# First 256 tokens of an attention and two-MoE kernel: x rounded in two steps, dense layers from slot 23, weight pieces by thirds

## The edit

The dense layers of the first batch's chunk 0 are planned from slot 23 instead of 25. The columns of x that they read are rounded in two steps: three of the four blocks of 128 features at slot 20, the fourth at slot 23. In the first batch's slots up to 23, the copy of the attention output (ScalarE) and its scaling (GpSimd) come before the threshold step and the subtraction of the same slot. The weight pieces are ordered by thirds of the 1536 columns, each third with its eight pieces of both matrices together, and TensorE waits for one third at a time. The pieces are staged in the output weights' buffer (`wo`) instead of that of the hidden layer (`hT`), and the first loads of the output weights wait until all pieces are split.

```diff
-A_FIRST = 25
+A_FIRST = 23
...
-        stage_w = hT[:, :, :].rearrange("p k c -> p (k c)")
+        stage_w = wo[:, :, :, :].rearrange("p j k n -> p (j k n)")
...
+        def piece_of(w):
+            return w // KD % 2, w % KD, w // (2 * KD)
...
+        TURN_END = [BEGIN[u + 1] - 1 for u in range(PAIRS)]
         X_SLOT = (BEGIN[PAIRS] + LAG_X, LAG_X - 1)
+        ROUND_FIRST = (TURN_END[2] + LAG_V + 3, TURN_END[3] + LAG_V + 2)
+        def x_count(batch, c):
+            return 2 * batch + c + 2
...
# load_wo, SyncE
                 if i >= 0:
                     made(sp, ("y", i // KD % 2, i % KD), i // KD // 2 + 1)
+                else:
+                    sp.wait_ge(w_low, PIECES)
...
# GpSimd
+            def lower_first_x(step):
+                of = (slice(0, PAIRS - 1), slice(PAIRS - 1, PAIRS))[step]
+                pool.wait_ge(x_high, step + 1)
+                pool.tensor_tensor(x_lo[:, of, 0:SIZES[0]], xT[:, of, 0:SIZES[0]],
+                                   x_hi[:, of, 0:SIZES[0]].bitcast(F32), ALU.subtract).then_inc(x_low, 1)
...
                 for s in range(SLOTS):
+                    early = g == 0 and s <= ROUND_FIRST[1]
+                    if early:
+                        scale_x(spread_at(g, s))
+                    if g == 0 and s in ROUND_FIRST:
+                        lower_first_x(ROUND_FIRST.index(s))
                     mask(stage(g, s, LAG_EXP))
...
                     widen(stage(g, s, LAG_V))
-                    scale_x(spread_at(g, s))
+                    if not early:
+                        scale_x(spread_at(g, s))
                     hidden(dense_units(g, s))
-                    if s == X_SLOT[0] and g < B:
-                        lower_x(2 * g, 0)
+                    if s == X_SLOT[0] and 0 < g < B:
+                        lower_x(g, 0)
...
# ScalarE
+            def round_first_x(step):
+                of = (slice(0, PAIRS - 1), slice(PAIRS - 1, PAIRS))[step]
+                act.wait_ge(x_copied, (NX_FIRST * (PAIRS - 1) // PAIRS, NX_FIRST)[step])
+                act.copy(x_hi[:, of, 0:SIZES[0]], xT[:, of, 0:SIZES[0]]).then_inc(x_high, 1)
...
+                    if early:
+                        copy_out(spread_at(g, s))
+                    if g == 0 and s in ROUND_FIRST:
+                        round_first_x(ROUND_FIRST.index(s))
                     w = s - FIRST_SPLIT if g == 0 else -1
...
-                    if s == X_SLOT[0] and g < B:
+                    if s == X_SLOT[0] and 0 < g < B:
                         round_x(g, 0)
...
# TensorE, dense
+                    if kind == "a" and chunk == 0 and c == 0 and u * P % PIECE == 0:
+                        pe.wait_ge(w_low, (u * P // PIECE + 1) * 2 * KD)
                     if kind == "a" and u == 0:
                         if g == 0:
-                            pe.wait_ge(w_low, PIECES)
                             pe.wait_ge(wg_in, 16)
-                        pe.wait_ge(x_low, 2 * chunk + c + 1)
+                        pe.wait_ge(x_low, x_count(chunk, c))
```

More of the change, by code:

```diff
@@ L546, in load_piece @@
                     sp.wait_ge(w_low, w - STAGES + 1)
-                src, kk, c = (w_a, w_b)[w // (3 * KD)], w // 3 % KD, w % 3
+                which, kk, c = piece_of(w)
                 sp.dma_start(stage_w[:, w % STAGES * PIECE:(w % STAGES + 1) * PIECE],
-                             src[kk * P:(kk + 1) * P, c * PIECE:(c + 1) * PIECE]).then_inc(piece_in[w % STAGES], 16)
+                             (w_a, w_b)[which][kk * P:(kk + 1) * P, c * PIECE:(c + 1) * PIECE]).then_inc(piece_in[w % STAGES], 16)
             def load_wo(batch, c, d):
@@ L611, in batch @@
                     if g == B and s == 10:
-                        sp.wait_ge(x_high, 2 * B)
-                        sp.wait_ge(x_low, 2 * B)
+                        sp.wait_ge(x_high, x_count(B - 1, 1))
+                        sp.wait_ge(x_low, x_count(B - 1, 1))
                         load_expert(0)
@@ L698, in hidden, with lower_x @@
                                            ALU.mult).then_inc(mlp_hidden, 1)
-            def lower_x(chunk, c):
-                pool.wait_ge(x_high, chunk + 1)
+            def lower_x(batch, c):
+                pool.wait_ge(x_high, x_count(batch, c))
                 pool.tensor_tensor(x_lo[:, :, 0:SIZES[c]], xT[:, :, FROM[c]:FROM[c] + SIZES[c]],
                                    x_hi[:, :, 0:SIZES[c]].bitcast(F32), ALU.subtract).then_inc(x_low, 1)
+            def lower_first_x(step):
[3 more added lines that the diff above has]
+                                   x_hi[:, of, 0:SIZES[0]].bitcast(F32), ALU.subtract).then_inc(x_low, 1)
             def routing_tables():
-                pool.wait_ge(x_high, 2 * B)
-                pool.wait_ge(x_low, 2 * B)
+                pool.wait_ge(x_high, x_count(B - 1, 1))
+                pool.wait_ge(x_low, x_count(B - 1, 1))
                 pool.iota(rank8[:, :], pattern=[[-1, E]], base=E, channel_multiplier=0,
@@ L734, in batch @@
                         pool.wait_ge(w_high, w + 1)
-                        at = w % 3 * PIECE
-                        pool.tensor_tensor(w_lo[:, w // (3 * KD), w // 3 % KD, at:at + PIECE],
+                        which, kk, c = piece_of(w)
+                        at = slice(c * PIECE, (c + 1) * PIECE)
+                        pool.tensor_tensor(w_lo[:, which, kk, at],
                                            stage_w[:, w % STAGES * PIECE:(w % STAGES + 1) * PIECE],
-                                           w_hi[:, w // (3 * KD), w // 3 % KD, at:at + PIECE].bitcast(F32),
+                                           w_hi[:, which, kk, at].bitcast(F32),
                                            ALU.subtract).then_inc(w_low, 1)
@@ L743, in batch @@
                     widen(stage(g, s, LAG_V))
-                    scale_x(spread_at(g, s))
+                    if not early:
+                        scale_x(spread_at(g, s))
                     hidden(dense_units(g, s))
-                    if s == X_SLOT[0] and g < B:
-                        lower_x(2 * g, 0)
+                    if s == X_SLOT[0] and 0 < g < B:
+                        lower_x(g, 0)
                     if s == X_SLOT[1] and g > 0:
-                        lower_x(2 * g - 1, 1)
+                        lower_x(g - 1, 1)
                     if s == X_SLOT[1] and g == B:
@@ L1097, in round_x, with copy_out @@
                 act.copy(x_hi[:, :, 0:SIZES[c]], xT[:, :, FROM[c]:FROM[c] + SIZES[c]]).then_inc(x_high, 1)
+            def round_first_x(step):
+                of = (slice(0, PAIRS - 1), slice(PAIRS - 1, PAIRS))[step]
+                act.wait_ge(x_copied, (NX_FIRST * (PAIRS - 1) // PAIRS, NX_FIRST)[step])
+                act.copy(x_hi[:, of, 0:SIZES[0]], xT[:, of, 0:SIZES[0]]).then_inc(x_high, 1)
+            def copy_out(got):
+                if not got:
+                    return
+                hf, m, n = got
+                turn, slot = turn_no(hf, m), (turn_no(hf, m) - 1) % 2
+                at = slot * 2 * P
+                act.wait_ge(rec_spread, turn)
+                if turn > 2:
+                    act.wait_ge(x_copied, turn - 2)
+                if TILE[m] == MIXED:
+                    act.copy(ox[:, slot, :].rearrange("p (h c) -> p h c", h=2)[:, :, 0:REST],
+                             oB[:, at:at + 2 * P].rearrange("p (h c) -> p h c", h=2)[:, :, 0:REST]
+                             ).then_inc(o_copied, 1)
+                else:
+                    act.copy(ox[:, slot, :], oB[:, at:at + 2 * P]).then_inc(o_copied, 1)
             def batch(g):
                 for s in range(SLOTS):
+                    early = g == 0 and s <= ROUND_FIRST[1]
                     got = stage(g, s, 0)
@@ L1109, in batch @@
                                  sB[:, :, 0:CH]).then_inc(scores_copied, 1)
+                    if early:
+                        copy_out(spread_at(g, s))
+                    if g == 0 and s in ROUND_FIRST:
+                        round_first_x(ROUND_FIRST.index(s))
                     w = s - FIRST_SPLIT if g == 0 else -1
                     if 0 <= w < PIECES:
-                        at = w % 3 * PIECE
+                        which, kk, c = piece_of(w)
                         act.wait_ge(piece_in[w % STAGES], 16 * (w // STAGES + 1))
-                        act.copy(w_hi[:, w // (3 * KD), w // 3 % KD, at:at + PIECE],
+                        act.copy(w_hi[:, which, kk, c * PIECE:(c + 1) * PIECE],
                                  stage_w[:, w % STAGES * PIECE:(w % STAGES + 1) * PIECE]).then_inc(w_high, 1)
```

## The computation

```python
# 4 batches, 8 heads, 576 positions, head size 64; the result is 2304 tokens x 512
scores = scale * np.matmul(q, k.transpose(0, 1, 3, 2))
kth = np.partition(scores, -32, axis=-1)[..., -32:-31]       # keep the 32 largest of a row
attn = softmax(np.where(scores >= kth, scores, -1e9))
x = (attn @ v), tokens x 512
a = x @ w_a; b = x @ w_b                                      # 512 -> 1536
x = (a * b) @ w_out                                           # 1536 -> 512
# then each token goes through the best of 8 experts: relu(x @ w1[e]) @ w2[e], times its gate
```

## Where the time went without the edit

| | us |
|---|---|
| median of 3 executions | 1259.23 (1258.39 to 1263.57) |
| the profiled execution, its own time | 1260.39 |
| its span in the profile | 1258.5 |
| TensorE (PE) busy | 1180.3 (94%) |
| VectorE (DVE) busy | 909.9 (72%) |
| ScalarE (ACT) busy | 746.3 (59%) |
| GpSimd (POOL) busy | 679.3 (54%) |

### Its profile

How to read it: one execution, slowest core, us unless ns; L and a number is a source line. 1 busy time by engine, 2 the same in 40 slices (tenths; PEclk the granted TensorE clock), 3 DMA queues, 4 the chain that set the end, 5 groups by cost and what they waited for, 6 DMA issues and landing times.

```text
span 1258.5 us, 23865 instructions
## 1 busy us (share of the span) xinstructions
PE 1180.3 (94%) x8168; PEld 1050.9 (84%) x8168; DVE 909.9 (72%) x1998; ACT 746.3 (59%) x1579; POOL 679.3 (54%) x714
## 2 busy tenths in 40 slices
PE   4666899999999999999999999999999999998998
PEld 2555789999799899889999979989877888887886
DVE  7999999999899998998999989600652553335500
ACT  5877788766788777777777667622113343433342
POOL 3766765544556545555654444521115766676833
PEclk9877899999999999999999999999979999999999
DMA  5321212311331321131131131052245145554100
GB/s 135 79 79 51 74 25 59 105 33 25 79 92 29 99 61 28 46 102 39 48 105 33 26 91 53 6 161 91 61 169 184 49 147 181 178 179 153 49 10 12
DMA packets 151284, 101.44 MB, mean 81 GB/s; under 512 B 81597, under 2 KB 130749, under 8 KB 151168
## 3 DMA queue, kind: packets, MB, share of 16 engines
q1 hardware_dynamic: 143664, 83.71, 22.9%
q0 software_dynamic: 4000, 11.28, 2.5%
q10 hardware_dynamic: 3504, 4.93, 1.1%
HBM read 90.46 MB, written 11.27 MB: 81 GB/s over the span
## 4 chain that ended last, share of the span: by engine, by line
PE 84%; DVE 12%; issue 1%; ACT 1%; POOL 0%; DMA 0%; POOLq 0%; SPq 0%; ACTq 0%; DVEq 0%
PE mB L1296 23%; PE mB L1309 15%; PE sB L1528 7%; PE mB L1528 7%; PE oB L1373 6%; PE sB L1348 6%; PE tB L1408 5%; DVE top L850 5%; DVE work L862 4%; PE mB L1533 3%; PE sB L1533 3%; PE tB L1568 2%; PE oB L1393 1%; PE mB L1319 1%; PE tB L1250 1%
## 5 line engine op out<-in xcount | busy, mean ns | idle before, releaser
L850 DVE MAX8 top<-work 128x8 f32<-128x576 f32 x432 | 304.3, 746 | 0.0
L662 POOL TENSOR_TENSOR score<-score,under 128x576 f32<-128x576 f32 x144 | 185.3, 1287 | 153.6 <-ACT under L1125 151.2
L1296 PE MATMUL mB<-x_hi,w_hi 128*128 128x256 f32 (+1 forms) x768 | 236.0, 307 | 4.8 <-POOL x_lo L703 2.5
L1296 PE MATMUL mB<-x_hi,w_lo 128*128 128x256 f32 (+1 forms) x768 | 228.5, 297 | 0.0
L1296 PE MATMUL mB<-x_lo,w_hi 128*128 128x256 f32 (+1 forms) x768 | 228.4, 297 | 0.0
L862 DVE MATCH_REPLACE8 work<-top,work 128x576 f32<-128x576 f32 x288 | 211.9, 744 | 0.0
L1309 PE MATMUL mB<-hT,wo 128*128 128x256 f32 (+1 forms) x768 | 195.2, 406 | 0.0
L1309 PEld LDWEIGHTS mB<-hT,wo 128*128 128x128 f32 x768 | 142.0, 190 | 35.1
L895 DVE CAST e_hi<-e_raw 128x4096 fp32r<-128x4096 f32 x16 | 47.9, 2992 | 162.9 <-SPq L635 115.3
L1296 PEld LDWEIGHTS mB<-x_hi,w_hi 128*128 128x128 f32 x768 | 147.0, 191 | 5.2 <-issue 2.7
L1296 PEld LDWEIGHTS mB<-x_lo,w_hi 128*128 128x128 f32 x768 | 147.2, 192 | 0.0
(11 more groups left out here) (181 smaller groups left out, 2419.5 us busy)
## 6 DMA issues: line engine op xcount, KB each, us to landing
e_raw<-in_moe_w_dram SPq DMA_DIRECT2D x16, 2048.0 KB, 12.4
wo<-in_moe_w_out_dram SPq DMA_DIRECT2D x32, 768.0 KB, 4.8
vsb<-in_v_dram SPq DMA_DIRECT2D x64, 128.0 KB, 2.5
qraw<-in_q_dram SPq DMA_DIRECT2D x63, 64.0 KB, 2.1
kraw<-in_k_dram SPq DMA_DIRECT2D x31, 128.0 KB, 2.5
rows_dram<-yrow ACTq DMA_DIRECT2D x15, 256.0 KB, 2.0
hT<-in_moe_w_a_dram SPq DMA_DIRECT2D x12, 256.0 KB, 3.2
hT<-in_moe_w_b_dram SPq DMA_DIRECT2D x12, 256.0 KB, 2.9
```

What stands on the lines that cost most here:

```text
L662: pool.tensor_tensor(score[:, m % RING, 0:S], score[:, m % RING, 0:S], under[:, :], ALU.subtract).then_inc(masked, 1)
L850: ins = dve.max(best8, src)
L1296: ins = pe.matmul(bank[:, 0:size], ww[:, w, kk, at], x[:, kk, 0:size], start=n == 0, stop=n == 3 * KD - 1)
```

## Measured

About level: a run takes 0.31% less time than it did.

| | before | after |
|---|---|---|
| median, us | 1262.34 (20 executions, 1258.39 to 1265.67) | 1257.89 (20 executions, 1255.64 to 1259.97) |
| ratio after / before | | 0.9969, 95% interval 0.996 to 0.9977 |
| profiled execution, own time | 1260.39 | 1257.12 |
| its span | 1258.5 | 1255.0 |
| TensorE / VectorE busy | 1180.3 / 909.9 | 1175.6 / 912.0 |

The median of before is here that of 20 executions, so it differs from the 1259.23 us of three above.

What follows compares the result with a forecast made beforehand. The prediction took VectorE to set the pace up to 150 us and TensorE to have no idle time from about 180 us. Of 5 us moved, 4 us were counted as kept: 1259.2 - 4 = 1255.2 us, range 1250.5 to 1260.

Steps and rivals of the forecast that it cites:

- VectorE bounds the stage up to 150 us, and TensorE's lead is carried to the end: Up to 150 us VectorE sets the pace; TensorE, without idle time from about 180 us, carries its lead to the end.
- 5.0 us of dense work move into slots 23 and 24: Dense work spread over 22 slots instead of 20 puts about 5.0 us into slots 23 and 24, where TensorE idled.
- The clock rises earlier, which "roughly pays": An earlier clock rise shortens attention matmuls of slots 24 and 25, roughly paying for slow dense matmuls; no separate size.
- Hiding x's rounding "is part of the same 4.5 us, not a second gain": Before slot 24's transposes and first dense matmul: rounding x in two steps hides idle time already counted, adding nothing.
- 1 of the 5 us is lost to VectorE: Between 150 and 250 us VectorE is nearly full, so relief partly becomes TensorE waits; 4 us of 5 kept.
- The order of the pieces and their new place cost nothing: Weight pieces' order and new staging place cost nothing, since no transfer is waited for there.
- The way to the other side, a starved VectorE: ScalarE's waits in slot 23 and slow dense matmuls before scores of slots 24 and 25 starve VectorE by 3 us: 1262 us.

## Looking back

### Why the time was forecast rightly, and why the account behind it was not

The main cause. From 174 us on TensorE had almost no idle time in the old kernel, so whatever delay it starts with there it carries to the end. The change takes 6.5 to 8 us of delay away ahead of that (6.5 us between the two traces with a narrowed search, 8 us estimated from the other two): TensorE idles less between 117 and 142 us, runs that stretch at a higher granted clock, and no longer waits 2.3 us for ScalarE at 162 us. TensorE then catches up with VectorE, which was already over 99% busy (69.72 us of 70 between 180 and 250 us in both kernels), and VectorE decides how much of it counts. With VectorE's search narrowed in slots 28 to 49, the change was worth 0.66% (ratio to before 0.9934; the narrowed search alone gave 1.0001); with the full search it is worth 0.31% (0.9969). A third to a half of the relief is lost to VectorE (by the medians, the narrowed search takes the change from 0.35% to 0.54%).

Point by point:

- **VectorE bounds the stage up to 150 us, and TensorE's lead is carried to the end.** Right. From the scores of slot 48 to the end the two kernels take 1002.7 and 1002.6 us.
- **5.0 us of dense work move into slots 23 and 24, where idle time of 4.5 us has room for them.** The room was there: from the scores of slot 23 to those of slot 26 TensorE idles 3.85 us instead of 8.20 us, 4.35 us less, with 36 dense matmuls more. But the worth of the moved work came only in part from this room. With VectorE out of the way, the kernel with dense layers from slot 23 reached slot 48 5.2 us before the same kernel with them from slot 25 (249.28 against 254.47 us; 3.7 us by the times, and the second of these executions was the slowest of seven). About 2.7 us of that were made by slot 26. The other 2.5 us are a wait in slot 30 for ScalarE's copy of a half product, which stands in all five kernels with dense layers from slot 25 (2.29 us in the old one) and in none of the three with slot 23. The forecast did not have this wait, so that 5.2 us came so near to 5.0 us is luck.
- **The clock rises earlier, which "roughly pays" for the dense matmuls that still run slowly.** The direction was right and the size was not: this is the step that failed. From 130 to 140 us the granted clock is 0.96 against 0.67. In the stretch from slot 23's scores to slot 26's, TensorE's busy time stayed the same (17.38 and 17.29 us) although the 36 dense matmuls, 4.3 us at full clock, came on top, so by this estimate the clock gave about 4.4 us over and above its costs. Together with the 4.35 us of idle time, and less 2.2 us by which the changed kernel started slot 23's scores later (118.82 against 116.62 us), that makes the relief of 6.6 us at slot 26. In another execution it was less: with the narrowed search in both kernels the same sum at slot 26 is 4.1 us, the granted clock of the changed one being 0.50 from 120 to 130 us there, against 0.84. With x rounded early and the dense layers left at slot 25, faster matmuls alone made 2.8 us of the 4.9 us of lead at slot 26. The forecast had also taken the old kernel's first dense matmul (0.55 us) for the last slow one: thirteen more follow it, 0.21 us apart up to 140.8 us, and 0.12 us apart behind. In the changed kernel they are 0.21 us apart from 127.5 to 130.7 us. According to the Trainium skill, "TensorE: Matmul & The Clock Gate", Part 1, the gate has two levels, 1.2 and 2.4 GHz, and the same kernel can meet the rise at different matmuls in different executions. The traces agree: the old kernel and the one with the narrowed search have the same program up to slot 28, and they started the scores of slot 26 at 142.20 and 140.69 us.
- **Hiding x's rounding "is part of the same 4.5 us, not a second gain".** Half right. The idle time is indeed shared: in the changed kernel the first dense matmul still waits 2.45 us for x, and only with the dense layers at slot 25 does that wait go. But the early rounding was worth more than its 2.5 us, as the clock rose earlier with it: alone, with the dense layers left at slot 25, the kernel ran at 0.9975 of the time before, 3.1 us, an interval that overlaps that of the whole change; with the narrowed search at 0.9963, 4.7 us. With the moved work on top the relief was 0.66%, 8.3 us (0.54%, 6.8 us, by the medians), and not 5 us.
- **1 of the 5 us is lost to VectorE.** The mechanism was right and the term several times too small: 3.0 us of new TensorE idle time between 180 and 250 us in the traces (66.66 against 69.65 us busy), and 4.4 us in the times (0.9969 against 0.9934; 2.4 us by the medians). The two errors, a relief too small by 2 to 3 us and a loss too small by 1 to 3 us, cancelled by luck, which is why a gain of 4 us came out. The time itself came out at 1257.9 us and not at 1255.2 us mainly because the three executions that it was counted from (1259.2 us) lay 3 us below the median of twenty.
- **The order of the pieces and their new place cost nothing.** Right: alone they ran at 1.0005 (0.9991 to 1.0019) of the time before. What they bring is that the hidden layer's buffer is free when the dense layers start early.
- **The way to the other side, a starved VectorE.** It did not come. TensorE's scores of slot 24 were 5.9 us later than before (131.15 against 125.27 us), but VectorE needed them only at 139.8 us, and it was busy 9.97 and 9.93 us of the two stretches from 120 to 140 us.

VectorE's limit can also be read from the traces alone, as a distance between a row of VectorE and one of TensorE. In the old kernel and then in the changed one:

```profile
202.13 1.40 DVE L850 MAX8 top<-score 128x8 f32<-128x576 f32 x2
243.83 0.29 PE L1348 MATMUL sB<-keys,q_both 128*128 128x288 f32 x1
```

```profile
202.17 1.40 DVE L877 MAX8 top<-score 128x8 f32<-128x576 f32 x2
240.31 0.30 PE L1393 MATMUL sB<-keys,q_both 128*128 128x288 f32 x1
```

In the three kernels with the full search and an early rounding, TensorE started the scores of slot 46 38.1 us after VectorE began the search of slots 36 and 37: 240.31 and 202.17 us with the change, 240.09 and 202.01 us with the dense layers at slot 25, 239.70 and 201.58 us with x rounded in one step. They came to it with leads of 2.2, 4.9 and 0.4 us at slot 26. In the old kernel the distance was 41.7 us (243.83 and 202.13 us): that is 3.6 us of slack between the two engines in this execution, and a relief of TensorE in front of it can bring no more. The profiled execution of the old kernel (1260.39 us) was faster than its median of 1262.34 us; in executions with more delay on TensorE the slack would be larger. That would fit gains above 3.6 us in the times (5.7 us with x rounded in one step) and the narrower spread after the change (1255.64 to 1259.97 us against 1258.39 to 1265.67), but no run shows it. The kernel with the dense layers at slot 25 had almost no idle time in the 70 us up to 250 us (TensorE busy 69.81 us), so its profiled execution reached the limit only just, after an early rise of the clock. How the 3.1 us of its times divide between the hidden wait and the clock is open, since each profile is of one execution. Open too is how much of the early rounding's worth comes from copying and scaling the attention output earlier, as no run changed that alone.

What is also open is whether rounding x in two steps costs something against one step (0.9969, 0.996 to 0.9977, against 0.9955, 0.9941 to 0.9969).

### What to carry to other kernels

Where two engines are both nearly full, measure the slack between them before adding up reliefs: the distance in time from one engine's step on an item to the other's step that depends on it, against the same distance where one waits for the other. In this case that slack capped the sum of all reliefs ahead of it: the first relief took most of it, and the next one looked worthless although it worked. And count every wait that the moved work touches, also those some slots behind it. To test a cap, speed up the suspected engine in both the old and the new kernel; one run alone does not tell a cap from a saving.

### What the runs showed of the hardware

When TensorE's clock rises moves single executions by 1 to 2 us. Two pairs of kernels have the same program up to slot 28. In the old kernel and the same with the narrowed search, the granted clock from 130 to 135 us was 0.58 and 0.70, and slot 26 started at 142.20 and 140.69 us; with x rounded early and dense layers from slot 25, it was 0.79 with the full search and 0.50 with the narrowed one, and slot 26 started at 137.32 and 139.30 us. Behind slot 48 the same instructions took 1001.4 to 1005.3 us over the eight traces, with mean granted clocks of 0.93 to 0.97 between 900 and 1000 us. So a difference of 1 us between two traces' spans says little here, and the lead at a given slot is the better reading.
